# A three-part kernel: another order of steps in its attention part, with keys and values loaded apart

## The edit

- `scores(a + 2)` stands ahead of `values(a)` (before, `scores(a + 1)` followed it), and `shift`, `expo`, `rsum`, `probs` and `place_q` move with it. Matmul counts stay as they are.
- Keys and values are two arrays and two transfers of 384 KB each, with semaphores of their own. The slot for keys is free behind `scores` of four units before, that for values behind its `values`.
- `stats` is three GpSimd operations in place of seven; two others (`stats_a`) form the term in the sum of exponentials and need only `expo1`. The gain is (square sum / 1024 + (1e-3 (e + 1e-9))^2)^(-1/2).
- `store_ln` is issued at the first `scores` that lies over 24 steps behind the fourth `tr`, not right behind it.
- Pieces 4 to 7 of the first layer's weights, which hold its second matrix, are converted one in each block, not two in each of the first two blocks.
- In the tail, the conversions of half 1 of `x2` (`ln_hi`, `ln_lo`) and `x2(1, ...)` itself are woven into the last tile's steps. The start is reordered likewise.

The steps of a block and the last ones of the tail:

```diff
 BLOCK_STEPS = (
-        ("scores", 4), ("x_hi", 2),
-        ("hidden", 0, 0), ("tr", -2), ("expo1", -1), ("shift", 4),
-        ("probs_t", 3),
-        ("hidden", 0, 1), ("spread", 3), ("x_lo", 2), ("expo", 4), ("solu", -1),
-        ("hidden", 0, 2),
-        ("values", 3), ("load_attn", 7), ("rsum", 4), ("square", -1),
-        ("scores", 5), ("probs", 4), ("place_q", 6), ("x_hi", 3),
-        ("hidden", 1, 0), ("stats", -1), ("shift", 5),
-        ("probs_t", 4), ("x_lo", 3), ("expo", 5), ("spread", 4),
-        ("hidden", 0, 3), ("rsum", 5), ("norm", -1), ("probs", 5), ("place_q", 7),
-        ("hidden", 1, 1), ("neg_max", 0), ("tr", -1),
-        ("values", 4), ("load_attn", 8), ("expo1", 0),
-        ("scores", 6), ("x_hi", 4), ("solu", 0),
-        ("hidden", 1, 2), ("shift", 6), ("square", 0),
-        ("probs_t", 5),
-        ("hidden", 1, 3), ("x_lo", 4), ("spread", 5), ("stats", 0),
-        ("hidden", 2, 0), ("neg_max", 1), ("expo", 6), ("rsum", 6),
-        ("values", 5), ("load_attn", 9), ("expo1", 1),
-        ("scores", 7), ("probs", 6), ("place_q", 8), ("x_hi", 5), ("solu", 1),
-        ("hidden", 2, 1), ("norm", 0), ("shift", 7), ("square", 1),
+        ("probs_t", 3), ("neg_max", -1), ("x_hi", 2),
+        ("hidden", 0, 0), ("place_q", 8), ("spread", 3), ("probs", 4), ("x_lo", 2),
+        ("scores", 5), ("load_q", 9), ("load_k", 9), ("expo1", -1), ("w1_lo", 3),
+        ("hidden", 0, 1), ("norm", -2), ("stats_a", -1), ("shift", 5),
+        ("hidden", 0, 2), ("solu", -1), ("expo", 5),
+        ("values", 3), ("load_v", 7), ("rsum", 5), ("square", -1),
+        ("probs_t", 4), ("place_q", 9),
+        ("hidden", 1, 0), ("tr", -2), ("probs", 5), ("x_hi", 3), ("spread", 4), ("stats", -1),
+        ("scores", 6), ("load_q", 10), ("load_k", 10), ("x_lo", 3),
+        ("hidden", 0, 3), ("shift", 6), ("norm", -1),
+        ("hidden", 1, 1), ("expo", 6), ("neg_max", 0), ("rsum", 6),
+        ("values", 4), ("load_v", 8), ("expo1", 0),
+        ("probs_t", 5), ("tr", -1), ("probs", 6),
+        ("hidden", 1, 2), ("x_hi", 4), ("spread", 5), ("stats_a", 0), ("solu", 0),
+        ("scores", 7), ("load_q", 11), ("load_k", 11), ("place_q", 10),
+        ("hidden", 1, 3), ("x_lo", 4), ("square", 0), ("shift", 7),
+        ("hidden", 2, 0), ("stats", 0), ("neg_max", 1), ("expo", 7),
+        ("values", 5), ("load_v", 9), ("rsum", 7), ("expo1", 1),
         ("probs_t", 6),
-        ("hidden", 2, 2), ("x_lo", 5), ("spread", 6), ("stats", 1), ("tr", 0),
-        ("hidden", 2, 3), ("expo", 7), ("rsum", 7),
-        ("values", 6), ("load_attn", 10), ("norm", 1), ("neg_max", 2), ("probs", 7), ("place_q", 9),
+        ("hidden", 2, 1), ("place_q", 11), ("probs", 7), ("x_hi", 5), ("solu", 1), ("spread", 6), ("stats_a", 1),
+        ("scores", 8), ("load_q", 12), ("load_k", 12), ("norm", 0), ("x_lo", 5),
+        ("hidden", 2, 2), ("shift", 8), ("square", 1), ("tr", 0),
+        ("hidden", 2, 3), ("expo", 8), ("stats", 1), ("w1_hi", 4),
+        ("values", 6), ("load_v", 10), ("rsum", 8),
 )
...
 TAIL = (
...
-        ("x2", 0, 1), ("neg_max", 22), ("expo1", 22),
-        ("x2", 0, 2), ("norm", 21), ("solu", 22), ("ln_hi", 0, 5), ("tr", 21), ("square", 22),
-        ("hidden", 23, 0), ("ln_lo", 0, 5), ("ln_hi", 0, 6), ("stats", 22),
-        ("x2", 0, 3), ("ln_lo", 0, 6), ("norm", 22),
-        ("hidden", 23, 1), ("ln_hi", 0, 7), ("tr", 22),
-        ("x2", 0, 4), ("ln_lo", 0, 7),
-        ("hidden", 23, 2),
+        ("x2", 0, 1), ("neg_max", 22), ("norm", 21), ("expo1", 22), ("tr", 21),
+        ("x2", 0, 2), ("ln_hi", 0, 5), ("solu", 22), ("stats_a", 22), ("ln_lo", 0, 5), ("square", 22),
+        ("hidden", 23, 0), ("ln_hi", 0, 6), ("stats", 22),
+        ("x2", 0, 3), ("ln_lo", 0, 6), ("norm", 22), ("tr", 22),
+        ("hidden", 23, 1), ("ln_hi", 0, 7), ("ln_lo", 0, 7),
+        ("x2", 0, 4),
+        ("hidden", 23, 2), ("ln_hi", 1, 0), ("ln_lo", 1, 0),
         ("hidden", 23, 3),
         ("x2", 0, 5), ("neg_max", 23), ("expo1", 23),
-        ("x2", 0, 6), ("solu", 23), ("square", 23),
-        ("x2", 0, 7), ("stats", 23), ("norm", 23), ("tr", 23),
+        ("x2", 0, 6), ("ln_hi", 1, 1), ("solu", 23), ("stats_a", 23), ("ln_lo", 1, 1), ("square", 23),
+        ("x2", 0, 7), ("ln_hi", 1, 2), ("stats", 23), ("ln_lo", 1, 2), ("norm", 23),
+        ("x2", 1, 0), ("ln_hi", 1, 3), ("tr", 23), ("ln_lo", 1, 3),
+        ("x2", 1, 1), ("ln_hi", 1, 4), ("ln_lo", 1, 4),
+        ("x2", 1, 2), ("ln_hi", 1, 5), ("ln_lo", 1, 5),
+        ("x2", 1, 3), ("ln_hi", 1, 6), ("ln_lo", 1, 6),
+        ("x2", 1, 4), ("ln_hi", 1, 7), ("ln_lo", 1, 7),
+        ("x2", 1, 5),
+        ("x2", 1, 6),
+        ("x2", 1, 7),
 )
```

The placing of stores and weight pieces in the list:

```diff
+    waiting = []
 
     def with_stores(step):
         add(step)
         if step[0] == "tr" and step[1] % GROUP == GROUP - 1:
-            add(("store_ln", step[1] // GROUP))
-            if step[1] // GROUP == HALVES - 2:
-                for c in range(4):
-                    add(("load_ln", 1, c))
+            waiting.append((step[1] // GROUP, len(s)))
+        if waiting and step[0] == "scores" and len(s) > waiting[0][1] + 24:
+            add(("store_ln", waiting.pop()[0]))
 
     for t in range(1, BLOCKS - 1):
         for kind, offset, *rest in BLOCK_STEPS:
-            if kind in OF_UNIT and t * HEAD_PAIRS + offset < UNITS:
-                add((kind, t * HEAD_PAIRS + offset))
-            elif kind not in OF_UNIT:
+            if kind in OF_UNIT:
+                if t * HEAD_PAIRS + offset < UNITS:
+                    with_stores((kind, t * HEAD_PAIRS + offset))
+            elif kind in ("w1_hi", "w1_lo"):
+                if t + offset < W1_PIECES:
+                    add((kind, t + offset))
+                    if (kind, t + offset) == ("w1_lo", KM):
+                        add(("load_w1", W1_PIECES - 1))
+            else:
                 with_stores((kind, t * TILES + offset, *rest))
-            if t <= 2 and (kind, offset) in (("expo", 5), ("expo", 7)):
-                i = KM + 2 * (t - 1) + (offset == 7)
-                add(("w1_hi", i), ("w1_lo", i))
```

The loads, the wait of `values`, and GpSimd:

```diff
@@ -424,14 +449,20 @@
 
         @block.sync
         def _(sp):
-            def load_attn(a):
-                slot = a % SLOTS
+            def load_q(a):
                 if a >= 2:
                     sp.wait_ge(s_place, a - 1)
                 sp.dma_start(q_raw[a % 2][:, :], q_in[a]).then_inc(s_q_in[a % 2], 16)
+
+            def load_k(a):
+                if a >= SLOTS:
+                    sp.wait_ge(s_scores, a - SLOTS + 1)
+                sp.dma_start(attn_buf[a % SLOTS][:, SEG:2 * SEG], k_in[a]).then_inc(s_k_in[a % SLOTS], 16)
+
+            def load_v(a):
                 if a >= SLOTS:
                     sp.wait_ge(s_values, a - SLOTS + 1)
-                sp.dma_start(attn_buf[slot][:, SEG:3 * SEG], kv_in[a]).then_inc(s_attn[slot], 16)
+                sp.dma_start(attn_buf[a % SLOTS][:, 2 * SEG:3 * SEG], v_in[a]).then_inc(s_v_in[a % SLOTS], 16)
...
             def values(a):
+                pe.wait_ge(s_v_in[a % SLOTS], 16 * (a // SLOTS + 1))
                 pe.wait_ge(s_spread, 2 * (a + 1))
...
+            placed_behind = [0, 0]
+
             def place_q(a):
                 pool.wait_ge(s_q_in[a % 2], 16 * (a // 2 + 1))
-                if a >= 2:
-                    pool.wait_ge(s_probs, a - 1)
+                if placed_behind[0]:
+                    pool.wait_ge(s_probs, placed_behind[0])
+                if placed_behind[1]:
+                    pool.wait_ge(s_stats, placed_behind[1])
                 if a >= SLOTS:
                     pool.wait_ge(s_scores, a - SLOTS + 1)
                 else:
@@ -1371,22 +1406,27 @@
                 view = prob[a % 2][:, :].rearrange("q (n k) -> q n k", k=WINDOW)
                 pool.tensor_tensor(view, view, sm[:, :].unsqueeze(2).to_broadcast([P, PAIRS, WINDOW]),
                                    ALU.mult).then_inc(s_probs, 1)
+                placed_behind[0] = a + 1
 
             def stats(n):
 
                 c = slice(n, n + 1)
                 if n == 0:
-                    pool.wait_ge(s_init, 5)
+                    pool.wait_ge(s_init, 4)
                 pool.wait_ge(s_square, n + 1)
-                then(pool.tensor_scalar(inv_sum[:, c], e_sum[:, c], 1e-9, 1.0, ALU.add, ALU.mult))
-                then(pool.tensor_tensor(inv_sum[:, c], inv_sum[:, c], minus_one[:, :], ALU.pow))
-                then(pool.tensor_scalar(var[:, c], sq_sum[:, c], inv_sum[:, c], inv_sum[:, c], ALU.mult, ALU.mult))
-                then(pool.tensor_scalar(var[:, c], var[:, c], 1.0 / D_FF1, 1e-6, ALU.mult, ALU.add))
-                then(pool.tensor_tensor(rstd[:, c], var[:, c], minus_half[:, :], ALU.pow))
-                then(pool.tensor_tensor(gain[:, c], rstd[:, c], inv_sum[:, c], ALU.mult))
+                then(pool.tensor_scalar(var[:, c], sq_sum[:, c], 1.0 / D_FF1, floor[:, c], ALU.mult, ALU.add))
```

(159 more changed lines are left out.)

## The computation

```python
# attention, for each chunk of 32 queries: window of 16 left, 32 own, 8 right, and 8 memory keys
scores = scale * np.matmul(q_c, k_full.transpose(0, 1, 3, 2))
scores = scores - np.max(scores, axis=-1, keepdims=True)
a = np.exp(scores)
a = a / (np.sum(a, axis=-1, keepdims=True) + 1e-09)
out[:, :, c_start:c_end] = np.matmul(a, v_full)
...
# first layer
h = x @ w_in
h_max = np.max(h, axis=-1, keepdims=True)
e = np.exp(h - h_max)
sm = e / (np.sum(e, axis=-1, keepdims=True) + 1e-09)
solu = h * sm
mu = np.mean(solu, axis=-1, keepdims=True)
var = np.mean((solu - mu) ** 2, axis=-1, keepdims=True)
ln = (solu - mu) / np.sqrt(var + 1e-06) * g_ln
return (ln @ w_out).astype(np.float32)
...
# second layer
h = x @ w_in
g = np.maximum(0.01 * h, h)
return (g @ w_out).astype(np.float32)
```

## The kernel as it stood

| | us |
|---|---|
| time before, median of 3 | 847.87 (845.37 to 848.17) |
| the profiled execution, its own time | 851.78 |
| its span | 850.0 |
| TensorE busy | 814.5 (96%) |
| VectorE busy | 544.6 (64%) |
| ScalarE busy | 453.3 (53%) |
| GpSimd busy | 116.4 (14%) |
| mean granted TensorE clock | 0.987 |

### Its profile

The page is one execution under the profiler, slowest core; times in us unless marked ns, Lnnn a source line. Parts: engine busy times, 40 slices in busy tenths (PEclk is TensorE's granted clock), DMA queues, the critical chain, the costliest instruction groups (busy, mean ns, idle before and its releaser), DMA issues.

```text
span 850.0 us, 13071 instructions
## 1 busy us (share of the span) xinstructions
PE 814.5 (96%) x4860; PEld 663.7 (78%) x4860; DVE 544.6 (64%) x899; ACT 453.3 (53%) x729; POOL 116.4 (14%) x268
## 2 busy tenths in 40 slices
PE   8988889798998999999999999999989999999998
PEld 7766667686786888888888888888767888888886
DVE  6778788675753245634745334456678789769875
ACT  3567667564853333625557446555654554555553
POOL 3354546443431000000000000000000000000000
PEclk9999999999998999999999999999999999999999
DMA  8638675837363897517766468544860660274001
GB/s 342 219 129 238 214 191 188 238 131 203 125 175 68 303 325 267 199 50 241 253 208 228 160 223 291 193 160 167 316 234 25 234 236 26 62 261 148 26 1 74
DMA packets 79887, 156.63 MB, mean 184 GB/s; under 512 B 6224, under 2 KB 35024, under 8 KB 79824
## 3 DMA queue, kind: packets, MB, share of 16 engines
q1 hardware_dynamic: 79824, 155.81, 55.0%
HBM read 99.16 MB, written 56.62 MB: 183 GB/s over the span
## 4 chain that ended last, share of the span: by engine, by line
PE 67%; DVE 3%; DMA 2%; ACT 1%; issue 1%; POOL 1%; SPq 0%; POOLq 0%; DVEq 0%; ACTq 0%
PE hid_a L697 15%; PE hid_b L697 14%; PE scores_a L697 12%; PE attn_ps L697 12%; PE scores_b L697 7%; PE probs_ps L697 6%; DMA g_blk<-g_scratch 1%; DMA g_scratch<-g_out 1%; DVE ring_lo L1092 1%; DVE g_blk L1229 1%; DVE lnT L1150 0%; DVE u L1139 0%; ACT u L862 0%; SPq L557 0%; ACT e L857 0%
## 5 line engine op out<-in xcount | busy, mean ns | idle before, releaser
L823 ACT ACTIVATE ring_hi<-g_blk 128x512 fp32r<-128x512 f32 x168 | 105.9, 632 | 111.7 <-PE hid_a L697 41.0
L1092 DVE TENSOR_TENSOR ring_lo<-g_blk,ring_hi 128x512 fp32r<-128x512 f32 x168 | 115.5, 691 | 36.2 <-ACT ring_hi L823 33.0
L960 ACT ACTIVATE g_out<-g_out 128x512 f32<-128x512 f32 x72 | 45.4, 630 | 91.4 <-DVE g_out L1208 60.2
L697 PE MATMUL hid_b<-ring_hi,w_hi 128*128 128x512 f32 x128 | 50.3, 393 | 2.9 <-DVE ring_lo L1092 2.9
L697 PE MATMUL hid_b<-ring_hi,w_lo 128*128 128x512 f32 x128 | 49.9, 390 | 0.0
L697 PE MATMUL hid_b<-ring_lo,w_hi 128*128 128x512 f32 x128 | 49.8, 389 | 0.0
L862 ACT ACTIVATE u<-u,shift,gain 128x1024 f32<-128x1024 f32 x24 | 29.8, 1242 | 37.0 <-POOL shift L1387 36.9
L1150 DVE STREAM_TRANSPOSE lnT<-u 128x1024 f32<-128x1024 f32 x24 | 29.7, 1238 | 28.2 <-ACT u L862 28.2
L697 PE MATMUL hid_a<-w_in_hi,xT_hi 128*128 128x512 f32 x96 | 41.2, 429 | 3.7 <-DVE u L1139 1.8
L697 PE MATMUL hid_b<-w_in_hi,xT_hi 128*128 128x512 f32 x96 | 42.0, 438 | 1.8 <-DVE xT_lo L1092 1.8
L697 PE MATMUL hid_b<-w_in_lo,xT_hi 128*128 128x512 f32 x96 | 38.8, 404 | 0.0
(11 more groups left out here) (208 smaller groups left out, 2185.1 us busy)
## 6 DMA issues: line engine op xcount, KB each, us to landing
attn_buf<-kv_in SPq DMA_DIRECT2D x32, 768.0 KB, 6.1
g_scratch<-g_out SPq DMA_DIRECT2D x96, 256.0 KB, 2.3
g_blk<-g_scratch SPq DMA_DIRECT2D x48, 512.0 KB, 6.9
ln_scratch<-lnT SPq DMA_DIRECT2D x24, 512.0 KB, 7.7
w_raw<-w_in SPq DMA_DIRECT2D x16, 512.0 KB, 4.3
q_raw<-q_in SPq DMA_DIRECT2D x32, 192.0 KB, 5.1
ln_even<-ln_scratch SPq DMA_DIRECT2D x12, 512.0 KB, 7.2
ln_odd<-ln_scratch SPq DMA_DIRECT2D x12, 512.0 KB, 6.7
```

The costliest lines, as they stand in the source:

```text
L697: mm = pe.matmul(psum, weights[i], data[j], start=first and n == 0, stop=last and n == 2, skip_group_check=goes_on)
L823: return act.activation(dst, src, ACT.Copy)
L960: act.activation(x, x, ACT.Prelu, alpha=0.01).then_inc(s_g[q], 1)
L1092: return ve.tensor_tensor(dst, x, hi.bitcast(f32), ALU.subtract)
```

## A guess before measuring

TensorE was taken to bound the first 280 us. Waits for keys, probabilities and converted half 14 us, other waits 3, clock 4, less 2 for new waits: 19 us off 847.87, so 829 us, 8 in 10 between 818 and 843.

## Timing with the edit

Run time went down by 1.1%.

The change took the kernel from 847.73 us to 837.62 us (836.02 to 839.4), a ratio of 0.9887, interval 0.9857 to 0.9917. On another chip, in one group with other kernels, it was 836.38 against 848.38 us, 0.9840 (0.9810 to 0.9869). Forecast were 829 us, 818 to 843.

A forecast was written before the change was run, and what follows sets the result against it.

The forecast's parts named there:

- What bounds the first 280 us: First 280 us: TensorE bounds the kernel, busy 253.3 us, with 26.7 us idle and about 11 us lost to the lower clock.
- a VectorE too full: Seven blocks: earlier softmax work delays hidden tiles on VectorE by 1 to 2 us each; about 852 us; slower 0.07.
- The statistics: Layernorm statistics on GpSimd: lose a 0.55 us inverse sum, 0.39 us scaling gets cheaper; the chain seldom ends a TensorE wait.
- The later store: Layernorm store: issued later, it no longer holds back loads behind it; meets 8.8 us of waits for keys and values.
- Scores ahead: Attention units: scores two units ahead give softmax the time of several matmul groups; meets 5.8 us of waits for probabilities.
- The tail: Last tile: layernorm pieces of half 1 made before its statistics chain; meets one 3.1 us wait for the converted half.
- three named waits: First 280 us: most of 8.8, 5.8 and 3.1 us (keys and values, probabilities, converted half) goes, say 14 us.
- 3 us for others: First 280 us: 3 us of TensorE's other waits goes.
- 4 us for the clock: First 280 us: the clock, 0.91 from 160 to 200 us, gives back an estimated 4 us.
- 2 us for new waits: First 280 us: new waits cost 2 us, as values need both the spread and later orders on four engines.

## Afterwards

### Why the time fell by 10 us and not by 19

**Main cause.** The gain comes with the short layernorm statistics on GpSimd (three operations in place of seven in the chain), next to keys and values in transfers of their own. With both of these and the old order of steps, stores and tail, the kernel took 836.24 us, the whole change 836.38 us on the same chip, and before 848.38 us. With the split transfers alone it took 849.04 us against 848.62: nothing. Statistics stand in GpSimd's queue ahead of a unit's probabilities, and their chains became some 1.6 us shorter (2.72 to 1.16 us in one place, where TensorE's wait fell from 2.27 to 0.72 us). What the shorter waits save is raised by the clock: with the split alone the clock averaged 0.93 from 40 to 64 us, and 1.00 with short statistics as well. The same chain stands in front of the first converted half of the layernorm, and TensorE's wait for that fell from 3.1 to 1.7 us. Of the 12.3 us between the profiled spans of these two kernels, 1.9 us arise before the statistics play a part and are not explained. Shown is that these two parts are enough for the whole gain, and that in the old order the short statistics decide it. Whether they do as much without the split, or inside the new order, was not run. In the trace of the whole change GpSimd's wait for a late q load, and no chain of statistics, stands in front of both long waits for probabilities (4.3 and 2.7 us). So that the new order with long statistics would gain as much is not ruled out.

**What bounds the first 280 us.** The prediction held that TensorE does, with 26.7 us of idle time and some 11 us lost to the clock. That was right: after, 13.8 us are idle and the clock is 0.99. Its rival was a VectorE too full, which would send the waits back under other names. That did not come: TensorE's waits for what VectorE makes fell from 9.4 to 4.3 us, with VectorE busy 34.6 of 40 us from 80 to 120 us. Nor do the rival's 852 us follow from its terms: 829 us with 17 us of waits back are 846, and 850 if the clock's 4 us don't come either.

**The statistics.** The prediction set them aside, as their chain "seldom ends a TensorE wait". This step failed. The row of the wait names the probabilities, but in GpSimd's queue the chain stood in front of them: with the split alone, TensorE's longest wait of this kind (2.27 us) lasted until 2.72 us of statistics, and the probabilities behind them, were done. Without the short statistics the old order gained nothing (0.9991 of before), with them 12 us (0.9840).

**The later store.** It was said to free the loads behind it, which would take away most of 8.8 us of waits for keys. This step failed too. The waits for keys did go, yet not by the store's later place: with the store put back right behind its transpose the kernel took 0.9863 of before, against 0.9887 and 0.9840 for the whole change. With keys and values split and nothing else changed, the row of waits for keys went as well, but 3.1 us in front of the scores stayed, behind a q that GpSimd got 7.0 us late. A store of the block loop holds SyncE for 5.4 to 7.0 us wherever it stands, and after the change it stands in front of a q load. That load is late, GpSimd waits 9.9 us for it, and TensorE 4.3 us for the probabilities. With the stores issued behind the loads of q and k, no wait of the loop lasts over 1.7 us: 829.85 us, 0.9776 of before. A like move of the first three stores in the kernel before gave 840.04 us against 848.38.

**Scores ahead.** They were said to give softmax time, worth most of 5.8 us. The move is smaller than it was described: the scores of two units ahead stood right behind the values before, and now stand two hidden groups in front of them. With the late q load the waits for probabilities became 8.1 us instead. And the order has a price that was not in the sum: a unit without waits takes 6.53 us after, and 6.21 in the best stretch of before. TensorE after, then before, from one group of values to the next (some hidden matmuls left out):

```profile
103.14 0.92 PE L721 MATMUL attn_ps<-diag,attn_buf 128*64 128x64 f32 x24
103.99 0.55 PE L707 MATMUL probs_ps<-ident,prob 128*128 128x128 f32 x3
104.30 0.47 PE L729 MATMUL hid_b<-w_in_hi,xT_hi 128*128 128x512 f32 x1
...
105.86 0.92 PE L695 MATMUL scores_b<-attn_buf 128*64 128x64 f32 x24
106.70 0.50 PE L729 MATMUL hid_b<-w_in_hi,xT_hi 128*128 128x512 f32 x1
...
109.67 0.51 PE L721 MATMUL attn_ps<-diag,attn_buf 128*64 128x64 f32 x10
```

```profile
122.82 0.92 PE L689 MATMUL attn_ps<-diag,attn_buf 128*64 128x64 f32 x24
123.57 0.87 PE L664 MATMUL scores_a<-attn_buf 128*64 128x64 f32 x24
124.37 0.50 PE L697 MATMUL hid_a<-w_in_hi,xT_hi 128*128 128x512 f32 x1
...
125.86 0.49 PE L676 MATMUL probs_ps<-ident,prob 128*128 128x128 f32 x3
126.11 0.48 PE L697 MATMUL hid_a<-w_in_hi,xT_hi 128*128 128x512 f32 x1
...
129.03 0.69 PE L689 MATMUL attn_ps<-diag,attn_buf 128*64 128x64 f32 x16
```

Scores and values work on 128*64 tiles, the rest on 128*128. Before, the two stand side by side and the tile shape changes twice in a unit; after, they stand apart and it changes four times, for 0.32 us more. The Trainium skill states in TensorEngine Tiling (Array Packing), Key Properties, that changing the tiling mode drains the engine. The unit of 6.53 us with four changes against 6.21 us with two agrees; that the changes of shape are the reason is inferred from the order, as no row shows a drain by itself. Over the 24 units or so of the loop this is an estimated 7 to 8 us. With scores moved back beside values the period was 6.21 us again, but idle time rose by 3.6 us, above all in waits for the hidden bank: 0.9818 of before, which is not clear of the change itself (0.9887 and 0.9840).

**The tail.** It was counted with 3.1 us of wait. Alone in the kernel before, with half of its pieces woven, it is worth 2.8 us (845.61 against 848.38 us). In the kernel after, its share can't be told (0.9888 without it); there, without the woven tail, the wait was not 3.1 but 1.7 us, as in the old order with short statistics.

**The sum.** The forecast took off 14 us for the three named waits, 3 us for others and 4 us for the clock, and put on 2 us for new waits. The named waits (keys, probabilities, converted half) went from 17.7 to 8.6 us, so 9.1 us and not 14, as those for probabilities grew by 2.3 us behind the late q load. The others went from some 8.7 to 5.0 us. In all, idle time fell by 12.9 us where 15 stood, and the clock gave back about 0.03 x 280 = 8 us where 4 stood. These 21 us are more than the 15.2 us between the profiled spans. The other way goes the order's price, the estimated 7 to 8 us, which had no term at all. It is about what is left between the two, so far as rounded clocks tell. So the mis-sized terms are the named waits and the missing one is the order; the move of the stores gave back 6.5 us (836.38 to 829.85 us, between chips whose before differ by 0.5). The time, 837.62 us, lay inside the range of 818 to 843. That is luck in part: the parts that were to carry the gain, later stores and scores ahead, were not needed for it, and the one set aside made the difference in the old order.

### What to carry to other kernels

A part that looks like housekeeping on a little used engine (GpSimd, 14% busy) can carry a change, if it stands in that engine's queue in front of what the critical engine waits for. Look where a long issue (a store of four transfers, 6 us) stands in the queue: here moving it later did nothing, and moving it behind the next urgent load gave 6.5 to 8 us. A wait whose row vanishes can stand on under another name, so look at the instruction and not only at the row. When an order is changed on TensorE, count how often the tile shape changes and put that in the sum.

### What the runs showed of the hardware

- Four transfers of 512 KB each, from 32 partitions each to DRAM, held SyncE for 5.4 to 7.0 us in the block loops. The next two loads took 2.0 to 2.7 and some 1.7 us to issue in the kernels before and after, where 0.33 us is usual.
- Behind idle times of 4.3 to 4.8 us in the block loop TensorE's clock fell to its lower level for several us (0.51 from 133 to 139 us, kernel after). Behind one of 2.27 us, with split transfers alone, the clock averaged 0.93 from 40 to 64 us; behind one of 2.7 us, in the kernel after, it was 1.00 from 160 to 200 us. So the length of a wait alone doesn't tell what the clock will do. The Trainium skill, in TensorE: Matmul & The Clock Gate, What's actually happening, says that lack of activity brings the lower clock; the 0.51 behind 4.3 us of idle time agrees.
- A unit of attention and hidden work costs 0.32 us more when its 128*64 groups are apart than when they are side by side (6.53 against 6.21 us).
